# A third worker: weight splits, table loads and ring loads moved to GpSimd and its converting transfers

## The edit

GpSimd, which had no work, gets a program of its own. It issues the loads of the even tables straight into their fp32r place (a transfer that converts f32 to fp32r), the loads of the odd tables in tile 0, and the ring loads, now from `tables` itself: the copy `scratch_t` and its transfers are gone, as are the table copies on ScalarE and VectorE. The high part of each of the 24 weight pieces is loaded by a second, converting transfer, and GpSimd computes the low part; ScalarE's `split_high` and VectorE's `split_low` are gone. The two differences `odd_terms` and the zeroing of two rows of `weo` move from VectorE to GpSimd. The factor 1/(2 pi) of the second layer's weights moves into the constants. SyncE loads the last quarter of w_in once the fifth even table is in.

```diff
-    return tables, dft.astype(np.float32)
+    return tables, (dft / math.sqrt(2 * math.pi)).astype(np.float32)
...
-        for n in range(2 * KT):
-            load_even_table(n)
+        sp.wait_ge(t_in[2 * KT - 2], 16)
         load_w1(3)
...
-            if t in MADE_IN:
                 load_rows(first + 5)
-                for i in range(3):
-                    load_ring(t, i)
             store(t - 1, 1)
...
-        table_parts(0)
-        table_parts(1)
...
-        split_high(0)
...
-        fold_odd(0)
         even_low(2)
-        fold_odd(1)
         weo_low(2)
         take_rows(0)
-        dve.wait_ge(t_in[VECTOR_TABLE], 16)
-        at_ = tables_at(VECTOR_TABLE, VECTOR_TABLE + 1)
-        dve.tensor_copy(tab_even[:, at_], stage_t[:, at_]).then_inc(te_hi_dve, 1)
         take_rows(1)
...
-                    split_low(0)
...
+    @block.gpsimd
+    def _(pool):
+        def load_table(odd, n):
+
+            at_ = tables_at(n, n + 1)
+            pool.dma_start(tab[odd][:, at_], tables[odd, :, at_]).then_inc((to_in if odd else t_in)[n], 16)
+
+        def load_ring(t, i):
+            b, phase = MADE_IN[t]
+            n = 12 * made.index(t) + i
+            if n >= 3:
+                pool.wait_ge(ring_used, n - 2)
+            pool.dma_start(ring[:, ring_at(i)], tables[i // 6, :, piece_at(2 * KT * phase + i % 6)]).then_inc(
+                ring_in[n % 3], 16)
+
+        def load_high(n):
+            name, p = order[n]
+            if n == order.index(("o1", 4)):
+                pool.wait_ge(w_sum, WQ)
+            elif n == order.index(("i2", 0)):
+                pool.wait_ge(rows_done, EARLY)
+            elif n == O2:
+                pool.wait_ge(rows_done, number[0, 1, 1] + 1)
+            elif n == O2 + 2:
+                pool.wait_ge(rows_done, INSIDE)
+            src = {"o1": w1o, "i2": w2i, "o2": w2o}[name]
+            pool.dma_start(split_to(n)[0], src[:, p * WP:(p + 1) * WP]).then_inc(high_in[n % 4], 16)
+
+        def split_low(n):
+            high, low = split_to(n)
+            if n == order.index(("o1", 6)):
+                for q in range(1, WQ):
+                    pool.wait_ge(w128_in[q], 16)
+            _, loaded, times = stage_of(n)
+            pool.wait_ge(loaded, 16 * times)
+            pool.wait_ge(high_in[n % 4], 16 * (n // 4 + 1))
+            pool.tensor_tensor(low, stage_of(n)[0], high.bitcast(F32), ALU.subtract).then_inc(split_lo, 1)
+
+        pool.wait_ge(x0_in[1], 16)
+        for n in range(2 * KT):
+            load_table(0, n)
+        pool.wait_ge(summed0, KT)
+        for e in range(2):
+            rows = pq0[:, :, :, :, e, :].rearrange("p t o j d -> p (t o) j d")
+            pool.tensor_tensor(odd_terms[e], rows[:, :, 0, :], rows[:, :, 1, :], ALU.subtract).then_inc(odd0, 1)
+        for n in range(4):
+            load_high(n)
+        for n in range(NW):
+            split_low(n)
+            if n == O2 + 1:
+                for i in range(O2 + 2, O2 + 6):
+                    load_high(i)
+            elif n + 4 < O2 + 2 or O2 + 6 <= n + 4 < NW:
+                load_high(n + 4)
+            if n in ODD_LOADS:
+                pool.wait_ge(h_done, n + 1)
+                load_table(1, ODD_LOADS.index(n))
+            if n == ZEROS_AFTER:
+                pool.wait_ge(h_done, NF)
+                for w in weo:
+                    pool.memset(w[0:1, 1, :].bitcast(F32), 0.0).then_inc(weo_zeroed, 1)
+        pool.wait_ge(split_lo, NW)
+        pool.wait_ge(rows_done, INSIDE)
+        for t in made:
+            pool.wait_ge(y2_out, 2 * t - 1)
+            for i in range(12):
+                load_ring(t, i)
...
-            if odd:
-                pe.wait_ge(to_in[phase], 16)
...
+            pe.wait_ge((to_in if odd else t_in)[KT * phase + kt], 16)
```

More of the change, by code:

```diff
@@ L171 @@
 ODD_SUMS = {3: 0, 5: 1}
-WEIGHTS_ZEROED = {1: 0, 5: 1}
-VECTOR_TABLE = 5
-ODD_COPIES, ODD_LOAD, EVEN_COPIES = range(2, 2 + 2 * KT), 9, range(2, 2 + 2 * KT)
+ZEROS_AFTER = 19
+ODD_LOADS = range(1, 1 + 2 * KT)
 WARM_UP = 12
@@ L208, in split_order, with program @@
             [("o2", p) for p in range(8)])
-def program(nc, ctx, x, x128, tables, consts, w1i, w1o, w2i, w2o, scratch_eo, scratch_a, scratch_t, out):
+def program(nc, ctx, x, x128, tables, consts, w1i, w1o, w2i, w2o, scratch_eo, scratch_a, out):
     def sem(name):
@@ L264, in program @@
     tab = [tab_even, tab_odd]
-    stage_t, = area(A_WI2 + 36864, A_Y1 + 8192, ("stage_t", [P, TW], F32))
     stage_a, = area(A_Y1 + 8192, A_GH, ("stage_a", [P, 4, WP], F32))
@@ L311, in program @@
     w128_in = [sem(f"w128_in{i}") for i in range(WQ)]
[L313 to L317, removed]
+    c_hi, c_lo = sem("c_hi"), sem("c_lo")
+    split_lo, high_in = sem("split_lo"), [sem(f"high_in{i}") for i in range(4)]
+    to_in = [sem(f"to_in{i}") for i in range(2 * KT)]
+    zeros_set, weo_zeroed = sem("zeros_set"), sem("weo_zeroed")
     zeroed, lsummed, lfolded, mirrored128, last_hi, last_lo = (
@@ L404, in row_sums @@
         return src, est0[:, PRODUCTS[r][1], :] if r in (1, 2) else est[0:rows, :], rows
[L406 to L413, removed]
     def odd_step(it):
@@ L440, in split_to @@
         return [w[:, p * WP:(p + 1) * WP] for w in {"o1": wo1, "i2": wi2}[name]]
-    def split_scale(n):
-        return 1 / (2 * math.pi) if order[n][0] == "i2" else 1.0
     @block.sync
@@ L451, in load_x0 @@
             sp.dma_start(x0[:, kt, :, :, :, :], x[0, kt].rearrange("o p r e d -> p o r e d")).then_inc(x0_in[kt], 16)
-        def load_even_table(n):
-            at_ = tables_at(n, n + 1)
-            sp.dma_start(stage_t[:, at_], tables[0, :, at_]).then_inc(t_in[n], 16)
         def load_split(n):
@@ L510, in load_rows @@
             sp.dma_start(xin[:, :, :, :], x[b, n % 6 // 2, n % 2]).then_inc(x_in, 16)
[L512 to L518, removed]
         def store(t, sign):
@@ L554, in _ @@
         load_raw(1)
-        sp.wait_ge(tab_st[0], 16 * 2 * KT)
-        sp.wait_ge(tab_st[1], 16 * 2 * KT)
         for t in range(1, NT):
@@ L572, in _ @@
                 load_rows(first + 5)
-                for i in range(3):
-                    load_ring(t, i)
             store(t - 1, 1)
             if t in MADE_IN:
-                for i in range(3, 9):
-                    load_ring(t, i)
                 store_rows(number[(*MADE_IN[t], 0)])
@@ L581, in _ @@
                     load_raw(3)
-                for i in range(9, 12):
-                    load_ring(t, i)
                 store_rows(number[(*MADE_IN[t], 1)])
@@ L633, in copy_w128 @@
                            wps[q][0:1, 1, :].rearrange("o (i k) -> o k i", k=P), ACT.Copy).then_inc(row_out, 1)
[L635 to L655, removed]
         act.wait_ge(zeroed, 1)
@@ L673, in _ @@
         weo_high(1)
-        table_parts(0)
-        table_parts(1)
         copy_w128(2)
         weo_high(2)
-        table_parts(2)
         even_high(2)
-        table_parts(3)
         copy_half(0)
-        table_parts(4)
         copy_half(1)
@@ L739, in side_work @@
                     rows_high(n, piece // 2, piece % 2)
[L740 to L745, removed]
             if odd_step(it) is not None:
                 odd_high(odd_step(it))
[L748 to L754, removed]
         pending = None
@@ L855, in even_low @@
                                   f[phase][0][:, kt, :, 0, :].bitcast(F32), ALU.subtract).then_inc(even_lo, 1)
[L857 to L861, removed]
         def sum_odd(phase):
@@ L918, in finish_rows @@
             subtract_rows(r, T - n, n).then_inc(rows_out, 1)
[L920 to L924, removed]
         dve.memset(zeros[:, :].bitcast(F32), 0.0).then_inc(zeros_set, 1)
@@ L1093, in _ @@
                 rows_fold(n, b, phase, piece // 2, piece % 2, step)
[L1094 to L1097, removed]
             if odd_step(it) is not None:
@@ L1230, in up @@
                         pe.wait_ge(eo_lo, it.t + 2)
+                    if it.index == 0 and it.t == 1:
+                        pe.wait_ge(weo_zeroed, 2)
                     at_ = slice(it.index * P, (it.index + 1) * P)
@@ L1378 @@
     scratch_a = nc.dram_tensor("scratch_a", (B, W), F32).ap()
-    scratch_t = nc.dram_tensor("scratch_t", (2, P, TW), F32).ap()
     with ExitStack() as ctx:
         program(nc, ctx, d["x"], d["x128"], d["tables"], d["consts"], d["w1i"], d["w1o"], d["w2i"], d["w2o"],
-                scratch_eo, scratch_a, scratch_t, out)
+                scratch_eo, scratch_a, out)
     result = launch(nc, [arrays], core_ids=[0])
```

## What the kernel has to compute

```
X = real(fft(fft(x, axis=1), axis=2))        # x: 4 x 3008 x 256, f32
h = X @ w_in;   g = relu(h) ** 2;  Y = g @ w_out      # 12032 tokens, 256 -> 2048 -> 256
h = Y @ w_in2;  g = h * cos(h);    out = g @ w_out2
```

## The kernel as it stood

| | |
|---|---|
| median of three runs | 1886.51 us |
| the profiled execution, its own time | 1887.34 us |
| its span in the profile | 1885.5 us |
| TensorE busy | 1871.9 us (99%), 8432 matmuls |
| VectorE busy | 1446.3 us (77%) |
| ScalarE busy | 1255.9 us (67%) |
| GpSimd busy | 0.2 us (4 instructions) |
| DMA | 97.95 MB, mean 52 GB/s |
| granted TensorE clock, mean | 0.999 |

### Its profile

The page is one execution under the profiler, slowest core; times in us unless marked ns, Lnnn a source line. Parts: engine busy times, 40 slices in busy tenths (PEclk is TensorE's granted clock), DMA queues, the critical chain, the costliest instruction groups (busy, mean ns, idle before and its releaser), DMA issues.

```text
span 1885.5 us, 21373 instructions
## 1 busy us (share of the span) xinstructions
PE 1871.9 (99%) x8432; PEld 1572.7 (83%) x8432; DVE 1446.3 (77%) x1730; ACT 1255.9 (67%) x1322; POOL 0.2 (0%) x4
## 2 busy tenths in 40 slices
PE   8999999999999999999999999999999999999999
PEld 6888888888888888888888888888888888888887
DVE  8989877877876877777788687687677777777666
ACT  6967756765765775676675576577667667667655
POOL 0000000000000000000000000000000000000000
PEclk9999999999999999999999999999999999999999
DMA  6642112103112211100110311200000000000000
GB/s 259 225 133 72 51 57 76 40 29 122 50 45 85 64 56 61 56 6 23 34 40 28 105 56 45 86 31 6 12 23 6 12 23 6 1 23 0 1 12 22
DMA packets 37812, 97.95 MB, mean 52 GB/s; under 512 B 4168, under 2 KB 17736, under 8 KB 37456
## 3 DMA queue, kind: packets, MB, share of 16 engines
q1 hardware_dynamic: 35696, 84.96, 13.4%
q10 hardware_dynamic: 2016, 11.64, 1.9%
HBM read 78.04 MB, written 26.29 MB: 55 GB/s over the span
## 4 chain that ended last, share of the span: by engine, by line
PE 97%; DVE 2%; DMA 1%; ACT 0%; SPq 0%; issue 0%; DVEq 0%; ACTq 0%
PE ps L1109 96%; DMA stage_t<-tables 1%; DVE u L1072 0%; DVE gh L1022 0%; ACT tab_even L638 0%; DVE kbuf L1059 0%; DVE u L1064 0%; DVE wo L923 0%; PE ps L1256 0%; DVE weo L1097 0%; DVE est L893 0%; SPq L448 0%; DVE gh L1019 0%; DVE u L1089 0%; DVE u L1065 0%
## 5 line engine op out<-in xcount | busy, mean ns | idle before, releaser
L1109 PE MATMUL ps<-gh,wo 128*128 128x502 f32 x4596 | 1089.7, 386 | 2.0 <-DVE gh L1022 1.6
L1109 PEld LDWEIGHTS ps<-gh,wo 128*128 128x128 f32 x4596 | 861.5, 188 | 169.4 <-DVE gh L1022 4.2
L1109 PE MATMUL ps<-y,wi 128*128 128x502 f32 x2304 | 546.3, 386 | 0.0
L1109 PEld LDWEIGHTS ps<-y,wi 128*128 128x128 f32 x2304 | 431.3, 188 | 80.9 <-issue 0.2
L1072 DVE TENSOR_TENSOR u<-kbuf,ps 128x1004 f32<-128x1004 int32 x192 | 230.3, 1200 | 308.7 <-ACT kbuf L805 308.7
L1022 DVE TENSOR_TENSOR gh<-u,gh 128x1004 fp32r<-128x1004 f32 x383 | 459.0, 1198 | 3.4 <-ACT gh L715 1.9
L805 ACT ACTIVATE kbuf<-ps 128x1004 int32<-128x1004 f32 x192 | 193.6, 1009 | 323.1 <-PE ps L1109 323.0
L790 ACT ACTIVATE u<-u 128x1004 f32<-128x1004 f32 x192 | 200.7, 1045 | 144.9 <-DVE u L1065 144.0
L1109 PE MATMUL ps<-eo,weo 128*128 128x502 f32 x1146 | 287.9, 386 | 0.0
L1109 PEld LDWEIGHTS ps<-eo,weo 128*128 128x128 f32 x1146 | 215.8, 188 | 41.2
L817 ACT ACTIVATE u<-u 128x1004 f32<-128x1004 f32 x192 | 200.4, 1044 | 68.4 <-DVE u L1072 68.4
(11 more groups left out here) (108 smaller groups left out, 341.5 us busy)
## 6 DMA issues: line engine op xcount, KB each, us to landing
xin<-x SPq DMA_DIRECT2D x36, 512.0 KB, 3.3
ring<-scratch_t SPq DMA_DIRECT2D x36, 378.0 KB, 4.3
out<-io SPq DMA_DIRECT2D x23, 502.0 KB, 3.5
io<-scratch_eo SPq DMA_DIRECT2D x11, 502.0 KB, 4.5
ring<-scratch_t SPq DMA_DIRECT2D x24, 190.0 KB, 3.5
ring<-scratch_t SPq DMA_DIRECT2D x12, 380.0 KB, 3.6
scratch_t<-tables ACTq DMA_DIRECT2D x8, 568.0 KB, 4.1
tab_odd<-scratch_t ACTq DMA_DIRECT2D x2, 1894.0 KB, 10.1
```

The lines of the kernel that those rows point to most:

```text
L1109: op = pe.matmul(out_, a, b, start=start and i == 0, stop=stop and i == len(todo) - 1)
```

## A guess before measuring

Behind the start TensorE was taken as the bound, busy for 99% of the span. The terms -2.4 - 0.6 + 0.5 - 1.5 + 1.0 = -3.0 us gave 1883.5 us, in a range of 1879.0 to 1891.0 us.

## Timing with the edit

Run time went up by 1.0%.

| | before | changed |
|---|---|---|
| median | 1886.89 us (4 runs, 1886.35 to 1888.36) | 1908.53 us (4 runs, 1899.17 to 1910.72) |
| ratio | | 1.0102, 95% interval 1.0089 to 1.0115 |
| profiled execution / its span | 1887.34 / 1885.5 us | 1899.17 / 1897.3 us |
| TensorE busy | 1871.9 us | 1875.5 us |
| GpSimd busy | 0.2 us | 99.0 us |

The changed kernel is slower by 1.0%. The profiled execution is its fastest one, with a span 11.8 us longer than before; the trace speaks of these 11.8 us alone, and the other three runs lost up to 11.6 us more.

A forecast was written before the change was run, and what follows sets the result against it.

The forecast's parts named there:

- The sign: Whole kernel: a gain of 3.0 us; chances faster 0.42, within 0.2% 0.34, slower 0.24.
- the cost of GpSimd's work to VectorE: GpSimd's reads and writes beside VectorE may hold it up where it has no slack, as from 50 to 70 us: +1 us.
- a first matmul of tile 0 2.4 us earlier: Start: 2.4 of 2.8 us of VectorE's odd differences and last table copy lie on the path to that matmul.
- the later tables: Start: GpSimd issues the tables after the second block of x, and they share the same DMA: +0.5 us.
- TensorE's wait of 1.55 us between 120 and 125 us: Tile 0: VectorE and ScalarE shed the other 23 splits, which should close this gap: -1.5 us.
- slow ring loads through GpSimd: 72 ring loads take longer than through SyncE; 0.3 us of TensorE waiting in each of 24 bursts: 7.2 us; slower 0.24.
- The forecast's other side, 1893 us: Time if ring bursts cost 7.2 us and the even tables come 2.4 us late in the start; slower 0.24.

## Looking back

### Why the prediction was wrong

The prediction was 1883.5 us, a gain of 3.0 us, in a range of 1879 to 1891; measured were 1908.53 us, ratio 1.0102 (1.0089 to 1.0115). The sign was wrong, and one term made it so: the cost of GpSimd's work to VectorE, put at 1 us.

**The step that failed: what GpSimd's work costs VectorE.** The forecast moved work to an idle engine and put 1 us on the interference. In the profiled execution of the changed kernel alone VectorE's rows were stretched by about 19 us: two operations on the rows of the third block of x took 3.91 instead of 0.76 us (+3.2) beside GpSimd's two differences of 128x768, two subtractions of 128x502 took 3.78 instead of 1.27 (+2.5), 24 subtractions of 128x1004 that make the low part of g had a mean of 1556 instead of 1199 ns (+8.5), and two tiny operations of 188 elements took 5.61 instead of 0.48 (+5.1). VectorE had little slack (19.71 of 20 us busy from 50 to 70 us before), so part of it went straight to TensorE, whose waits up to the end of tile 0 rose from 10.0 to 18.2 us.

**The main cause, shown.** With the 24 low splits and the two odd differences given back to VectorE, and every converting transfer left on GpSimd, the kernel took 1886.27 us, ratio 0.997 (0.9937 to 1.0002) to the kernel before, which ran from 1886.64 to 1902.98 us in that session, and its tile 0 ended 13.3 us earlier in the trace than the changed kernel's (156.10 against 169.40 us). So the main cause is GpSimd's arithmetic beside VectorE, not the transfers: with it gone, no loss is left within the interval. In the profiled execution of the changed kernel the end of tile 0 moved by 11.1 us (from 158.26 us) of 11.8 in all.

**Why it grew from 1 to several us at a time.** Idle subtractions on GpSimd in late tiles of the old kernel, on data nobody shares, stretched VectorE's 1.20 us subtraction to 2.07 us at most: the two engines took turns, and the span grew by 3.8 us at most. That is up to 0.9 us for VectorE at each meeting, and most of it was hidden from TensorE. With a transfer issued ahead of each subtraction the same row took up to 4.74 us, with two memsets of one partition ahead of four subtractions up to 5.17 us, and the kernel with both took 1934.91 us against 1887.13 us in one execution of each. With only satisfied waits between them it stayed at 2.08 us. The changed kernel's GpSimd program is that mixture: split (the subtraction that makes a low part), issue, split, and near the end of tile 0 two one-partition memsets and four splits. A memset alone did not do it: with all subtractions back on VectorE, its subtraction took 1.20 us beside one of 1x2048. But one that had begun ahead of a split was still held through both memsets, 3.54 us, and took 9.27 us in all, in the variant with only the two differences given back and the order moved. Why VectorE keeps its turn in one pattern and loses it in the other was not settled: subtraction, issue, subtraction gave 1.31 us rows at one alignment, and the patterns compared here differ in alignment too.

The Trainium skill's page "SBUF — State Buffer", section "SBUF: two separate sides", says that VectorE and GpSimd share one pair of ports as an exclusive lock for the whole instruction, which a VectorE operation needs in a two-port performance mode, or with two SBUF inputs against a GpSimd one that reads SBUF. The trace agrees in which subtractions it hits: VectorE's operations with one operand in PSUM kept their 0.72, 0.68 and 0.67 us beside GpSimd, those with two SBUF inputs did not. The operation of 188 elements has one SBUF input and took 5.37 instead of 0.24 us; no row shows its mode. What was measured goes beyond a wait for one instruction: VectorE lost several turns in a row.

**The clock, left out of the sum.** The forecast had no term for it. Behind TensorE's wait of 3.99 us at the change of layers its granted clock stood at 0.50 instead of 1.00, and the next 24 matmuls took 8.45 instead of 5.56 us, 2.9 us on top. The old kernel with only a pause of 4.7 us there ended its tile 0 7.0 us later and showed the same 0.50. A third to two fifths of the loss at such a place is the clock's.

**The order of GpSimd's program was not the main cause.** The splits that ScalarE awaited for 5.09 us before that wait were queued behind a load that could not start. Even there VectorE had a part: ScalarE's first result was ready at about 111.4 us (110.44 and half of the 1.91 us of two operations), but VectorE, held in the operation of 5.37 us, took it up only at 113.06 us, about 1.6 of the 3.99 us. With that load moved behind the splits the wait vanished, and the kernel still took 1.0073 times the old one (1.0039 to 1.0107): the splits met VectorE elsewhere, with one row of 8.08 us. A smaller share of the order is neither shown nor excluded.

**The start.** Forecast was a first matmul of tile 0 2.4 us earlier than 33.43 us, less 0.5 us for the later tables. It came at 33.86 us. With the differences back on VectorE it came at 32.66 us, so the transfers that replaced the table copies win 0.8 us; moving the differences lost 1.2 us against that, through the 3.91 us row. Giving back the differences alone, with the splits left on GpSimd, moved the first matmul by the same 1.2 us.

**What was right, or did no harm.** TensorE's wait of 1.55 us between 120 and 125 us was forecast to close. It did, the same matmuls ran without a wait at 133.42 us, but others opened, of 3.99 us from 110 us on and of 1.89 us at 139 us. The rival named as strongest, slow ring loads through GpSimd, did not happen: they landed in 4.3 us as before (378 KB) and 4.5 instead of 3.5 us (190 KB), and TensorE waited 0.2 us for them in all. The forecast's other side, 1893 us, lay below the measured time and named the wrong mechanism.

Open stays the spread of the changed kernel, 1899.17 to 1910.72 us: only its fastest execution has a trace. That long rows fall at other places from execution to execution would explain it. A rival is a stretch of slower matmuls: in two traces of variants TensorE took 115.01 instead of 110.00 us for a tile, at a mean of 396 instead of 385 ns, a granted clock of 1.00 and no wait, and the old kernel's own executions spread over 16 us in that session. No trace of the changed kernel's slower runs decides between the two.

### What to carry to other kernels

Idle time of GpSimd is not free capacity while VectorE has no slack: price each GpSimd subtraction that overlaps a VectorE operation with two SBUF inputs at its own length on VectorE, and several times that where transfer issues or small memsets stand between. Give GpSimd the transfers, which cost nothing measurable here, and put its arithmetic where VectorE has slack or works from PSUM. And count a TensorE wait of about 4 us at one and a half times its length or more: 3.99 us cost 2.9 us more here, and 4.7 us cost 2.3 us more.

### What the runs showed of the hardware

- VectorE's 1.20 us subtraction took up to 9.27 us beside GpSimd in tile 0 of one variant (subtractions, transfer issues and memsets), 1.20 us beside a 1x2048 memset alone, and up to 5.17 us in a late tile beside two 1x512 memsets and four 128x512 subtractions that shared no data with it.
- A VectorE row of such length in the timeline is mostly waiting: the page of the profile counts it as busy, so VectorE's total (1445.3 us against 1446.3) hid that it had 29 instructions less to run and was held up instead.
- A 128x512 subtraction took 1.30 us on GpSimd and 0.69 us on VectorE, so even unhindered the moved work takes nearly twice as long. The issue of a converting load kept GpSimd for 0.57 us.
- 24 matmuls of 502 columns took 5.56 us at a granted clock of 1.00, and 8.45 us where it was 0.50 for the first six of those us. In two variants matmuls of this size took a mean of 396 instead of 385 ns over a whole tile at a granted clock of 1.00, for a reason that no run shows.
